# Gate columns made on the chip, queries' tables made by ScalarE, and a new order of the first loads

### What is the reference?

```python
state = gamma * state + einsum('bhd,bhe->bhde', k[:, :, t], v[:, :, t])   # over t
y[:, :, t] = scale * einsum('bhd,bhde->bhe', q[:, :, t], state)
...
logits = x @ w_gate                              # x: 3072 x 512, w_gate: 512 x 8
order = argsort(-logits.flatten())               # best pair first; 384 rows to each expert
...
h = maximum(x[mask] @ w1[e], 0.0); out[mask] = h @ w2[e]
...
h = x @ w_in
g = maximum(h, 0.0) + log1p(exp(-abs(h)))
out = g @ w_out
```

### Which lines change?

- `gate_cols` is no longer loaded with a copy for every partition (2048 KB). The eight gate columns are loaded three times into a cleared tile (rows 0 to 7, 64 to 71, 96 to 103); VectorE splits them into three bf16 parts in five instructions; GpSimd makes a 0/1 pattern (`gate_pick`); eight matmuls (`spread_gate`) add the parts up in every partition, into two of the three banks in which the outputs also go; ScalarE copies the even columns out and VectorE the odd ones. Four of the matmuls stand behind outputs(0), four behind scores(2).
- Of the queries' tables only the one for chunk 1 is loaded; ScalarE makes those of chunks 2 to 5 by multiplying the one before by a constant of the head.
- `gate_rows`, `ktab` and the mask's halves have semaphores of their own, and the loads are issued in a new order, some of them behind a wait on an earlier load. qk(1) comes behind the gate parts, `small`, the mask, kv(0) and ktab.
- The matmuls that only keep TensorE busy are 10 instead of 20 behind each of the first two scores.
- ScalarE sums the products of row 22 after it has copied rowT of row 23 instead of before.

```diff
+    per_chunk = np.repeat(gamma ** P, Dh).reshape(n_pair, 2 * Dh).T
     small = {
+        "per_chunk": per_chunk,
+        "spread": (i[:, None] % 64 == np.arange(E)).astype(float) + (i[:, None] == 96 + np.arange(E)),
...
+        gate_raw, gate_rest = unused[:, 0], unused[:, 1]
+        gate_parts = sbuf(attn, "gate_parts", [P, D], BF16)
+        gate_pick = sbuf(attn, "gate_pick", [P, E, P], BF16)
...
-            def load_qtab(c):
-                e.dma_start(qtab[:, c], c_qtab.rearrange("p (c a b) -> p c a b", c=NCH, a=NPAIR)[:, c]).then_inc(ld_qtab[c], 16)
 
             load_qk(0)
-            e.dma_start(mask[:], c_mask.rearrange("p (a b) -> p a b", a=2)).then_inc(ld_mask, 16)
+            w.wait_ge(raw_clear, 1)
+            for at_row in (0, 64, 96):
+                e.dma_start(gate_raw[at_row:at_row + E, :], gate_c.rearrange("(e d) -> e d", e=E)).then_inc(ld_gate, 16)
+            e.dma_start(small[:], c_small).then_inc(ld_const, 16)
+            for half in range(2):
+                e.dma_start(mask[:, half], c_mask.rearrange("p (a b) -> p a b", a=2)[:, half]).then_inc(ld_mask[half], 16)
+            load_kv(0)
+            e.dma_start(ktab[:], c_ktab.rearrange("p (a b) -> p a b", a=NCH)).then_inc(ld_ktab, 16)
             load_qk(1)
-            load_kv(0)
-            e.dma_start(ktab[:], c_ktab.rearrange("p (a b) -> p a b", a=NCH)).then_inc(ld_const, 16)
-            e.dma_start(small[:], c_small).then_inc(ld_const, 16)
-            e.dma_start(gate_rows[:], gate).then_inc(ld_const, 16)
-            load_qtab(1)
+            w.wait_ge(ld_mask[1], 16)
+            e.dma_start(qtab[:, 1], c_qtab.rearrange("p (c a b) -> p c a b", c=NCH, a=NPAIR)[:, 1]).then_inc(ld_qtab, 16)
+            e.dma_start(gate_rows[:], gate).then_inc(ld_rows, 16)
             load_kv(1)
+            w.wait_ge(ld_kv[0], 16)
             load_qk(2)
-            load_qtab(2)
+            w.wait_ge(ld_qk[1], 16)
             load_kv(2)
+            w.wait_ge(ld_kv[1], 16)
...
-                    if n + RING - 1 < NCH:
-                        load_qtab(n + RING - 1)
...
-                if n == 0:
-                    e.dma_start(gate_cols[:].rearrange("p e d -> p (e d)"), gate_c.partition_broadcast(P)).then_inc(ld_gate, 16)
...
+                if n == 1:
+                    w.wait_ge(gate_by_act, E // 2)
+                if n == 2:
+                    w.wait_ge(gate_by_dve, E // 2)
...
-                w.wait_ge(ld_const, 48)
+                w.wait_ge(ld_const, 16)
...
+                w.wait_ge(ld_rows, 16)
...
+            def spread_gate(x):
+                w.wait_ge(pick_made, 1)
+                w.wait_ge(part_made, 5)
+                if x >= 2:
+                    w.wait_ge((gate_by_act, gate_by_dve)[x % 2], x // 2)
+                e.matmul(psum[:, Y_BANKS[1 + x % 2], :], gate_pick[:, x, :], gate_parts[:], start=True, stop=True).then_inc(gate_spread, 1)
 
             keep_busy(30, Y_BANKS[2])
             for n in range(NT + 3):
                 if n < NT:
                     scores(n)
                     if n < 2:
-                        keep_busy(20, Y_BANKS[2])
+                        keep_busy(10, Y_BANKS[2])
+                    if n == 2:
+                        for x in range(E // 2, E):
+                            spread_gate(x)
                 if 1 <= n <= NT:
                     outputs(n - 1)
+                    if n == 1:
+                        for x in range(E // 2):
+                            spread_gate(x)
...
+            def next_table(c):
+                if c == 2:
+                    w.wait_ge(ld_qtab, 16)
+                    w.wait_ge(ld_const, 16)
+                else:
+                    w.wait_ge(qtab_made, NPAIR * (c - 2))
+                for a in range(NPAIR):
+                    e.activation(qtab[:, c, a, :], qtab[:, c - 1, a, :], ACT.Copy,
+                                 scale=per_chunk[:, a:a + 1]).then_inc(qtab_made, 1)
+            made_dots = [0]
+            def keep_dots(m):
+                n_dve = E - pool_experts(m)
+                for x in range(n_dve, E):
+                    i = (x - n_dve) % 2
+                    made_dots[0] += 1
+                    w.wait_ge(products, made_dots[0])
+                    e.activation(product[:, i], product[:, i], ACT.Copy, accum_out=logits[:, x, m:m + 1]).then_inc(act_dots, 1)
+            next_table(2)
             for n in range(NT + 3):
                 if 1 <= n <= NT:
                     keep_rows(n - 1)
+                if n == 1:
+                    for x in range(0, E, 2):
+                        w.wait_ge(gate_spread, x + 1)
+                        e.copy(gate_cols[:, x, :], psum[:, Y_BANKS[1], :]).then_inc(gate_by_act, 1)
+                if 1 <= n <= NCH - 3:
+                    next_table(n + 2)
...
                     if m == NT - 1:
-                        w.wait_ge(ld_const, 48)
+                        keep_dots(m - 1)
                         e.mul(minus[:], ident, -1.0).then_inc(negated, 1)
                         keep_high(0)
                         keep_high(1)
-                elif 2 <= n < NT + 2:
-                    n_dve = E - pool_experts(m)
-                    for x in range(n_dve, E):
-                        i = (x - n_dve) % 2
-                        dots += 1
-                        w.wait_ge(products, dots)
-                        e.activation(product[:, i], product[:, i], ACT.Copy, accum_out=logits[:, x, m:m + 1]).then_inc(act_dots, 1)
+                elif 0 <= m < NT - 2:
+                    keep_dots(m)
...
         def vector_program(e):
             w = Waits(e)
+            e.memset(gate_raw, 0.0).then_inc(raw_clear, 1)
             e.memset(ones[:], 1.0).then_inc(ones_set, 1)
-            w.wait_ge(ld_const, 48)
-            e.tensor_copy(before[:], small[:, at["before"][0]:at["before"][1]])
-            e.tensor_copy(lane[:], small[:, at["lane"][0]:at["lane"][1]]).then_inc(tabs_set, 1)
+            w.wait_ge(ld_gate, 48)
+            e.tensor_copy(gate_parts[:], gate_raw).then_inc(part_made, 1)
+            w.wait_ge(part_made, 1)
+            e.tensor_tensor(gate_rest, gate_raw, gate_parts[:], ALU.subtract).then_inc(part_made, 1)
+            w.wait_ge(part_made, 2)
+            e.tensor_copy(gate_parts[64:P], gate_rest[64:P]).then_inc(part_made, 1)
+            w.wait_ge(part_made, 3)
+            e.tensor_tensor(gate_rest[96:P], gate_rest[96:P], gate_parts[96:P], ALU.subtract).then_inc(part_made, 1)
+            w.wait_ge(part_made, 4)
+            e.tensor_copy(gate_parts[96:P], gate_rest[96:P]).then_inc(part_made, 1)
             dots = 0
             slot_dot = [0, 0]
             for n in range(NT + 3):
                 if n < NT:
                     w.wait_ge(scored, n + 1)
-                    w.wait_ge(ld_mask, 16)
                     if n >= 2:
                         w.wait_ge(y_ready, n - 1)
                     for half in range(2):
+                        w.wait_ge(ld_mask[half], 16)
                         e.tensor_tensor(score[:, n % 2, half, :], psum[:, S_BANK + 2 * (n % 2) + half, :], mask[:, half, :],
                                         ALU.mult).then_inc(masked, 1)
+                if n == 1:
+                    for x in range(1, E, 2):
+                        w.wait_ge(gate_spread, x + 1)
+                        e.tensor_copy(gate_cols[:, x, :], psum[:, Y_BANKS[2], :]).then_inc(gate_by_dve, 1)
+                if n == 2:
+                    w.wait_ge(ld_const, 16)
+                    e.tensor_copy(before[:], small[:, at["before"][0]:at["before"][1]])
+                    e.tensor_copy(lane[:], small[:, at["lane"][0]:at["lane"][1]]).then_inc(tabs_set, 1)
                 m = n - 2
                 if 0 <= m < NT and m not in GATE_ON_PE:
                     w.wait_ge(row_out, m + 1)
-                    w.wait_ge(ld_gate, 16)
+                    w.wait_ge(gate_by_act, E // 2)
+                    w.wait_ge(gate_by_dve, E // 2)
...
+            w.wait_ge(ld_const, 16)
+            e.tensor_copy(gate_pick[:], spread.unsqueeze(2).to_broadcast([P, E, P])).then_inc(pick_made, 1)
...
-                        w.wait_ge(ld_qtab[c], 16)
+                        if c == 1:
+                            w.wait_ge(ld_qtab, 16)
+                        else:
+                            w.wait_ge(qtab_made, NPAIR * (c - 1))
...
-                        w.wait_ge(ld_const, 48)
+                        w.wait_ge(ld_ktab, 16)
...
-                    w.wait_ge(ld_gate, 16)
+                    w.wait_ge(gate_by_act, E // 2)
+                    w.wait_ge(gate_by_dve, E // 2)
```

More of the change, by code:

```diff
@@ L170, in build @@
         GATE_ON_PE = (0, 1, NT - 1)
-        ld_mask = sem("ld_mask")
+        ld_mask = [sem(f"ld_mask{i}") for i in range(2)]
+        ld_ktab = sem("ld_ktab")
         ld_const = sem("ld_const")
+        ld_rows = sem("ld_rows")
         ld_gate = sem("ld_gate")
-        ld_qtab = [sem(f"ld_qtab{c}") for c in range(NCH)]
+        ld_qtab = sem("ld_qtab")
```

(12 more changed lines are left out.)

### What did one profiled run look like?

The page is one execution under the profiler, slowest core; times in us unless marked ns, Lnnn a source line. Parts: engine busy times, 40 slices in busy tenths (PEclk is TensorE's granted clock), DMA queues, the critical chain, the costliest instruction groups (busy, mean ns, idle before and its releaser), DMA issues.

```text
span 1032.8 us, 17048 instructions
## 1 busy us (share of the span) xinstructions
PE 1005.2 (97%) x6145; PEld 902.7 (87%) x6145; DVE 731.1 (71%) x2509; ACT 517.3 (50%) x1052; POOL 159.3 (15%) x146
## 2 busy tenths in 40 slices
PE   8999888899999999999999999999999999999997
PEld 7999844788889889988998889988998999989996
DVE  2899978887788778877887788778877643454321
ACT  1466555435463546354635463546354645453543
POOL 3799901100010002000200010001000110011001
PEclk9999989999999999999999999999999999999999
DMA  9888624510142014201430133013401350033000
GB/s 353 299 285 278 230 88 143 194 42 1 64 147 76 1 62 133 92 1 62 123 102 1 62 115 110 1 62 95 131 1 62 98 161 28 1 112 114 1 1 31
DMA packets 30276, 102.31 MB, mean 99 GB/s; under 512 B 3952, under 2 KB 4080, under 8 KB 30064
## 3 DMA queue, kind: packets, MB, share of 16 engines
q1 hardware_dynamic: 26352, 88.63, 26.0%
q0 software_dynamic: 3840, 12.59, 3.7%
HBM read 88.62 MB, written 12.58 MB: 98 GB/s over the span
## 4 chain that ended last, share of the span: by engine, by line
PE 83%; POOL 7%; DVE 5%; DMA 2%; issue 2%; ACT 1%; SPq 0%; POOLq 0%; DVEq 0%
PE psum L726 26%; PE psum L728 25%; PE psum L727 25%; POOL product L1294 4%; POOL kdec L1284 1%; POOL qdec L1280 1%; PE psum L588 1%; PE psum L719 1%; DMA rows_io<-x_rows,tok 1%; PE psum L657 1%; DMA gate_rows<-gate 1%; PE psum L646 1%; PE psum L574 1%; DVE hits L1014 1%; PE psum L604 1%
## 5 line engine op out<-in xcount | busy, mean ns | idle before, releaser
L1226 DVE SCALAR_TENSOR_TENSOR soft<-psum,soft 128x384 f32<-128x384 f32 x128 | 71.2, 556 | 129.1 <-ACT soft L907 128.6
L726 PE MATMUL psum<-mT_hi,kept 128*128 128x384 f32 x416 | 145.5, 350 | 0.0
L728 PE MATMUL psum<-mT_hi,kept 128*128 128x384 f32 x416 | 140.1, 337 | 0.0
L727 PE MATMUL psum<-mT_lo,kept 128*128 128x384 f32 x416 | 139.9, 336 | 0.0
L903 ACT ACTIVATE soft<-psum 128x384 f32<-128x384 f32 x128 | 63.0, 492 | 132.9 <-PE psum L728 132.9
L728 PE MATMUL psum<-kept,a_lo 128*128 128x512 f32 x312 | 123.6, 396 | 0.0
L727 PE MATMUL psum<-kept,a_hi 128*128 128x512 f32 x312 | 123.1, 394 | 0.0
L726 PE MATMUL psum<-kept,a_hi 128*128 128x512 f32 x312 | 122.0, 391 | 0.0
L1307 POOL DMA_INDIRECT rows_io<-x_rows,tok x24 | 25.2, 1051 | 577.0 <-DVE tok L1192 572.1
L913 ACT CAST a_hi<-soft 128x384 fp32r<-128x384 f32 x128 | 65.7, 513 | 92.8 <-DVE soft L1226 92.8
L726 PE MATMUL psum<-xT_hi,wa_hi 128*128 128x384 f32 x256 | 89.7, 350 | 0.4 <-DVE xT_lo L1199 0.4
(11 more groups left out here) (159 smaller groups left out, 2271.3 us busy)
## 6 DMA issues: line engine op xcount, KB each, us to landing
w_raw<-w_expert SPq DMA_DIRECT2D x64, 512.0 KB, 3.6
chunk<-qkv SPq DMA_DIRECT2D x48, 512.0 KB, 6.1
w_raw<-w_mlp SPq DMA_DIRECT2D x37, 512.0 KB, 3.5
x_rows<-row SPq DMA_DIRECT2D x24, 256.0 KB, 2.9
gate_cols<-gate_c SPq DMA_DIRECT2D x1, 2048.0 KB, 16.9
qtab<-c_qtab SPq DMA_DIRECT2D x5, 256.0 KB, 10.0
mask<-c_mask SPq DMA_DIRECT2D x1, 512.0 KB, 5.5
rows_io<-x_rows,tok POOLq DMA_INDIRECT x24, 3.5
```

Of the source, the lines that this page charges most:

```text
L726: e.matmul(o, lh, rh, start=start, stop=False, skip_group_check=True)
L727: e.matmul(o, lh, rl, start=False, stop=False, skip_group_check=True)
L728: return e.matmul(o, ll, rh, start=False, stop=stop, skip_group_check=True)
L1226: e.scalar_tensor_tensor(out=q, in0=psum[:, work_bank(("step", s)), 0:CAP], scalar=0.0, in1=q, op0=ALU.max, op1=ALU.add).then_inc(soft_don ...
```

### What were the times without the change?

| what | value |
| --- | --- |
| median of 3 runs | 1034.71 us |
| profiled execution, own time | 1034.78 us |
| its span | 1032.8 us |
| mean granted TensorE clock | 0.988 |
| PE busy | 1005.2 us (97%) |
| DVE busy | 731.1 us (71%) |
| ACT busy | 517.3 us (50%) |
| POOL busy | 159.3 us (15%) |

### Did it help?

The edit hardly moved the run time (+0.5%).

| kernel | median, us | lowest to highest, us | runs |
| --- | --- | --- | --- |
| before | 1033.76 | 1031.22 to 1038.99 | 11 |
| changed | 1040.49 | 1036.45 to 1042.72 | 11 |

The ratio of the changed kernel to the one before is 1.005, with a 95% interval of 1.0035 to 1.0064: about 5.2 us slower (3.6 to 6.6). The two medians alone differ by 6.73 us; the size of the loss is taken from the ratio and its interval. The profiled execution of the changed kernel took 1040.84 us, near the median, with a span of 1039.0 us and a mean granted TensorE clock of 0.986.

A forecast was written before the change was run, and what follows sets the result against it. The prediction took TensorE's chain to set the pace at first, then VectorE and GpSimd, busy without a gap. Spreading +4.0 us less 0.8 us at the end gave +3.2 us: 1037.7 us, range 1034 to 1040.5.

The forecast's parts named there:

- Less data brings no earlier start: At the opening: about 3 MB fewer loads ready the masks sooner, but scores(1), waiting for qk(1), still starts near 11 us.
- The way to the other side: At the opening: qk(1) by 8.5 us, outputs(0) at 9.5, spreading mostly hidden, about 1031 us; chance of faster 0.15.
- The spreading puts outputs(1) some 4 us later: Between outputs(0) and outputs(1): four ScalarE copies with matmuls and handovers end about 5.7 us behind outputs(0); +4.0 us.
- Outputs(0) near 13 us, as before: TensorE's opening: outputs(0) starts near 13 us, TensorE idles longer before, its slow stretch stays; no cost in the sum.
- A credit of 0.8 us at the end: End of the stage: row 23's rowT copy no longer waits for row 22's sums; -0.8 us.
- VectorE and GpSimd keep the shift they begin with: After the opening: both engines are busy without a gap, so they and all that follows keep the starting shift.

### Why was the prediction right in direction and small in size?

The forecast was +3.2 us, the measured loss 5.2 us. The median of 1040.49 us lies 0.01 us under the upper end of the stated range (1040.5): that it fell inside is luck, because a cost of some 2 us was missing from the sum. (The sum of +3.2 on the 1034.71 us before gives 1037.9; the forecast said 1037.7, and why is not said.)

The main cause of the loss is that the spreading of the gate columns stands on TensorE's chain between the outputs of tile 0 and those of tile 1: outputs(1) started 5.80 us behind outputs(0) instead of 1.68. With the columns loaded again and the spreading taken out, the time was 1034.68 us and its ratio to the kernel before 0.9994; with the spreading moved into an earlier wait of TensorE, 1035.62 us and 1.001; in the changed kernel, 1040.49 us and 1.005. The second cause is a longer stretch at TensorE's low clock.

- **Less data brings no earlier start: right.** The forecast was that the masks come sooner while scores(1) waits for qk(1) until about 11 us. The masks ran at 8.62 us, scores(1) at 11.11 us. The way to the other side, qk(1) by 8.5 us, did not happen. With the gate columns loaded again (2 MB) and no spreading the time was that of the kernel before, so this load had cost nothing.
- **The spreading puts outputs(1) some 4 us later: right.** The forecast was 5.7 us from the end of outputs(0) to outputs(1), by four copies of 0.59 us behind ScalarE's row copy and as much again for each matmul and its handovers. It was 5.80 us in the changed kernel, against 1.68 before (the forecast had 1.75): 4.12 us more. It was 5.80 us too in two traces with busy matmuls in TensorE's wait and the clock at 1.00, so the copies and handovers set it, not TensorE's speed.
- **"Outputs(0) near 13 us, as before", with TensorE's slow stretch as it was: this step failed, in its size.** The prediction saw that TensorE would be idle longer and put no cost on it, as if the low stretch of the kernel before (scores(2) in 1.83 us) only stayed. TensorE was idle for 3.35 us ahead of scores(1); then the granted clock was 0.56 between 10 and 15 us and 0.50 between 15 and 20 us, the lower of its two levels (1.2 GHz) most of the time. Scores(1) took 2.08 us, against 1.16 in the kernel before. Outputs(0) began 1.30 us later than before and took 1.56 us longer: 2.9 us in this trace that the sum held as nothing. Scores(2) was now at full speed (1.16 us). With 50 busy matmuls in the wait ahead of scores(1), and the clock at 1.00 in the trace, outputs(0) did start at 12.87 us, so the forecast of 13 holds at full clock only. With busy matmuls in every wait the median was 2.4 us lower. The Trainium skill (TensorE: Matmul & The Clock Gate, Part 1: The HAM clock gate) says that the throttled state is the default and that activity releases it, and its table has two states, 1.2 and 2.4 GHz; the traces agree on two rates, with scores at 1.16 and 2.08 us.
- **A credit of 0.8 us at the end: right.** From the end of GpSimd's last product to the complete logits it was 3.46 us before (129.11 to 132.57) and 2.71 us after (136.48 to 139.19): 0.75 us. The traces of the experiments, all with the new order, have 2.71 to 3.18 us, so a credit of 0.3 to 0.75.
- **Left out of the sum: 0.4 us for a table.** ScalarE makes the table of chunk 5 ahead of the copy of row 0's logits, and outputs(3) waited 0.41 us for that copy (at 37.29 us). GpSimd's last product ended 7.37 us later than before, while outputs(1) was 6.98 us later.
- **VectorE and GpSimd keep the shift they begin with: right.** The 6.98 us at outputs(1), 0.4 for the table and 0.75 given back make 6.6, and the logits were complete 6.62 us later.

How much of the 6.98 us is which can be estimated from the traces. At full clock, with busy matmuls in the wait, outputs(1) started at 21.57 us instead of 25.40, so the low stretch cost the changed kernel 3.83 us. The kernel before had one too: its outputs(0) took 3.87 us instead of the 2.90 of full clock, and its scores(2) 1.83 instead of 1.16, together 1.64 us. By this estimate the clock added 2.2 us and the spreading 4.8 us. The spreading costs without any low clock: in the two traces at full clock that have it in its place, the logits were complete at 135.38 and 135.61 us, 2.8 and 3.0 us later than in the kernel before.

Why the low stretch was so long is not settled. In both traces of the changed kernel it lasted some 10 us; with the columns loaded again and no spreading some 3 us, though it began with the same work on TensorE and a slow scores(1), and ended ahead of the place where the spreading would stand. So no trace shows the spreading as what made it long, and how far the return to the time of the kernel before is owed to a shorter low stretch stays open.

### What carries over to other kernels?

Work that replaces a load goes where its engines wait for something else, not between two links of the chain that sets the pace: the same eight matmuls and eight copies cost some 5 us behind outputs(0) and nothing that can be told from noise in the wait ahead of scores(1). A round of copy, matmul and bank handover took some 1.1 us here (20.90 to 25.25 us for four), where the copy alone takes 0.59; whether more banks would shorten it was not tested. When loads are put in a new order, look at which engine waits now, and for how long: a TensorE that idles ahead of the chain can pay a second time in its clock (some 2 us here).

### What did the runs show of the hardware?

- The time of one kernel goes with the mean granted clock of the run: the changed kernel took 1042.5 and 1042.7 us in its two runs at 0.982, 1036.5 and 1037.0 us in those at 0.992. Such a spread is larger than the effects in question, so single traces (that of the run with 50 busy matmuls, at 1037.26 us against a median of 1039.44) mislead.
- TensorE can be at work nearly all the time and stay at the low clock: between 15 and 20 us of the changed kernel it was busy for 4.78 of 5.00 us at a granted clock of 0.50. In a second trace of it (1043.54 us) it was busy all through from 26 to 30 us, and the clock fell from 1.00 to 0.50 at about 27 us.
- Idle stretches of 0.84 and 1.33 us ahead of scores(1) left it at full speed (1.16 us); those of 2.91, 3.02, 3.35 and 3.61 us were followed by the slow form (2.08 us). The length of one idle stretch does not decide it alone: with six matmuls of the spreading in the wait no stretch was longer than 1.16 us, and scores(1) took 2.08 us all the same.
- The granted clock of the view does not show the start: scores(0) of the changed kernel took 2.08 us at 4.91 us, where the clock stands at 1.00; with the columns loaded again and 50 busy matmuls it took 1.16 us at 4.77 us.
- VectorE instructions that ran beside GpSimd's making of `gate_pick` (1.04 us) took longer: a cast of 64x512 elements took 1.24 us beside it in one trace of the changed kernel (1040.84 us) and 0.42 us ahead of it in the other (1043.54 us), and the subtraction of 32x512 behind it took 0.69 us in the one and 1.53 us, beside it, in the other.
